# Splitting the z products of a blocked triangular inverse into two 64x64 corners of the array

**Trace summary.** How to read it: one execution, slowest core, us unless ns; L and a number is a source line. 1 busy time by engine, 2 the same in 40 slices (tenths; PEclk the granted TensorE clock), 3 DMA queues, 4 the chain that set the end, 5 groups by cost and what they waited for, 6 DMA issues and landing times.

```text
span 1072.3 us, 27609 instructions
## 1 busy us (share of the span) xinstructions
PE 905.8 (84%) x10768; PEld 840.6 (78%) x10768; DVE 686.0 (64%) x1055; ACT 516.7 (48%) x889; POOL 517.7 (48%) x441
## 2 busy tenths in 40 slices
PE   2568787787878787877889979899899999999998
PEld 1457675676667666757888979889899999999998
DVE  6668999799979999969684481934534333333331
ACT  3557877687868777756442231423422222222220
POOL 4556878687867787626552342524132132122210
PEclk9779999899989999988999999999999999999999
DMA  8002121112121213113202011023210110110000
GB/s 287 2 10 61 33 62 40 56 32 62 32 64 32 62 31 100 45 61 98 87 16 74 1 44 44 15 95 119 81 45 16 30 44 15 29 44 15 29 24 23
DMA packets 36908, 55.13 MB, mean 51 GB/s; under 512 B 6464, under 2 KB 33344, under 8 KB 36800
## 3 DMA queue, kind: packets, MB, share of 16 engines
q1 hardware_dynamic: 36800, 53.59, 15.4%
HBM read 39.42 MB, written 14.16 MB: 50 GB/s over the span
## 4 chain that ended last, share of the span: by engine, by line
PE 38%; issue 23%; POOL 17%; DVE 17%; ACT 3%; POOLq 0%; DMA 0%; DVEq 0%; SPq 0%; ACTq 0%
PE bank L817 11%; PE bank L819 11%; PE bank L818 11%; POOL alo L1754 5%; POOL nat L1745 3%; DVE r L1241 3%; POOL beta_mask L1729 3%; POOL ksq L1724 2%; POOL ub_t L1761 1%; POOL nat L1748 1%; DVE turns L1237 1%; DVE r L1239 1%; DVE turns L1235 1%; DVE z L1249 1%; PE bank L644 1%
## 5 line engine op out<-in xcount | busy, mean ns | idle before, releaser
L1679 ACT ACTIVATE h_hi<-bank 128x384 fp32r<-128x384 f32 x96 | 47.2, 492 | 149.8 <-PE bank L819 149.6
L1055 DVE TENSOR_TENSOR zt<-bank,const 128x512 f16<-128x512 f32 x144 | 98.8, 686 | 27.0 <-PE bank L644 24.8
L1754 POOL TENSOR_TENSOR alo<-wfull,ahi 128x512 f16<-128x512 f32 x96 | 111.3, 1163 | 8.5 <-ACT ahi L1418 7.6
L1367 DVE SCALAR_TENSOR_TENSOR h_lo<-bank,h_hi 128x384 fp32r<-128x384 f32 x96 | 53.3, 556 | 95.5 <-ACT h_hi L1679 95.5
L1418 ACT ACTIVATE trit<-bank 128x512 f16<-128x512 f32 x144 | 85.5, 594 | 34.7 <-PE bank L673 31.8
L817 PE MATMUL bank<-xn_hi,w_hi 128*128 128x384 f32 x288 | 97.0, 337 | 4.4 <-issue 2.5
L817 PE MATMUL bank<-wtok,z 128*128 128x384 f32 x288 | 97.9, 340 | 2.7 <-DVE z L1249 2.6
L818 PE MATMUL bank<-wtok,z 128*128 128x384 f32 x288 | 97.2, 338 | 0.0
L819 PE MATMUL bank<-wtok,z 128*128 128x384 f32 x288 | 97.1, 337 | 0.0
L819 PE MATMUL bank<-xn_hi,w_lo 128*128 128x384 f32 x288 | 97.0, 337 | 0.0
L818 PE MATMUL bank<-xn_lo,w_hi 128*128 128x384 f32 x288 | 96.8, 336 | 0.0
(11 more groups left out here) (168 smaller groups left out, 2847.7 us busy)
## 6 DMA issues: line engine op xcount, KB each, us to landing
kq<-k_tokens SPq DMA_DIRECT2D x24, 192.0 KB, 2.4
kq<-q_tokens SPq DMA_DIRECT2D x24, 192.0 KB, 2.5
vall<-v_tokens SPq DMA_DIRECT2D x4, 1152.0 KB, 12.5
vraw<-v_tokens SPq DMA_DIRECT2D x24, 192.0 KB, 2.7
x_attention<-y_t SPq DMA_DIRECT2D x24, 192.0 KB, 1.9
xn<-x_attention SPq DMA_DIRECT2D x4, 1152.0 KB, 5.6
x_second<-ut SPq DMA_DIRECT2D x24, 192.0 KB, 1.9
x<-x_second SPq DMA_DIRECT2D x8, 576.0 KB, 4.1
```

Source lines behind the costliest of these rows:

```text
L1055: v.tensor_tensor(first_half(zt[lv], lv), compact(bank_z, lv), mask, ALU.mult).then_inc(z_sb, 1)
L1367: v.scalar_tensor_tensor(h_lo[:, f, :], banks[2 + f % 3][:, 0:TB], 0.0, h_hi[:, f, :].bitcast(F32), ALU.max, ALU.subtract).then_inc(hlo_ok, 1)
L1679: a_.activation(h_hi[:, f, :], banks[2 + f % 3][:, 0:TB], ACT.Relu).then_inc(hhi_ok, 1)
L1754: g_.tensor_tensor(alo[o % RING][part], wfull[u % 2][:, :, :], ahi[o % RING][part], ALU.subtract)\
```

**Timings so far.**

| what | value |
|---|---|
| median time | 1068.82 us |
| profiled execution: its own time | 1074.13 us |
| its span | 1072.3 us |
| TensorE matmul, weight load | 905.8 us (84%), 840.6 us (78%) |
| VectorE | 686.0 us (64%) |
| ScalarE, GpSimd | 516.7 us (48%), 517.7 us (48%) |
| mean granted TensorE clock | 0.965 of full speed |
| TensorE instructions | 10768 matmuls, 10768 weight loads |

**Task.**

```python
# q, k, v: [4, 8, 768, 48]   beta: [4, 8, 768]
k_n = k / (norm(k) + 1e-6)
state = zeros(B, H, D, D)
for t in range(S):
    y[:, :, t] = einsum('bhd,bhde->bhe', q[:, :, t], state)
    v_old = einsum('bhde,bhd->bhe', state, k_n[:, :, t])
    state += beta[:, :, t] * einsum('bhd,bhe->bhde', k_n[:, :, t], v[:, :, t] - v_old)
x = moe(y)        # x@w_theta, cos, sin, two token mixes, u + relu(u @ w_ch)
out = moe2(x)     # normalisation, relu(x @ w_ch1) @ w_ch2
```

**Change tried.** In levels 0 to 4 head 0 is formed as before, and it alone has `start=True`. Heads 1 to 7 get two products each: rows 0 to 63 with the first half of the blocks, and rows 64 to 127 with the second half, each with a 64x64 part of `ahi` and 32 columns. Level 5 is as before. The two other corners of these heads are not written any more, so the bank is set to zero once at the start; the mask is zero there.

```diff
                 dst, src = compact(bank_z, lv), first_half(tri[i], lv)
-                for h in range(H):
-                    x = mm(dst[:, h], ahi[i][:, 0, h, :], src[:, h], start=(h == 0), stop=(h == H - 1))
+                if lv == LEVELS - 1:
+                    for h in range(H):
+                        x = mm(dst[:, h], ahi[i][:, 0, h, :], src[:, h], start=(h == 0), stop=(h == H - 1))
+                else:
+                    k = dst.shape[2] // 2
+                    mm(dst[:, 0], ahi[i][:, 0, 0, :], src[:, 0], start=True, stop=False)
+                    for h in range(1, H):
+                        for half in range(2):
+                            rows, blocks = slice(64 * half, 64 * half + 64), slice(k * half, k * half + k)
+                            x = mm(dst[rows, h, blocks], ahi[i][rows, 0, h, rows], src[rows, h, blocks],
+                                   start=False, stop=(h == H - 1))
                 x.then_inc(z_mm, 1)
...
                     v.memset(s_lo[:, :], 0.0).then_inc(pads, 1)
+                    v.memset(bank_z[:, :], 0.0)
                     for lv, x in enumerate(zt):
```

**After the run.** The edit cost 1.3% of the run time.

| kernel | median, us | ratio to before, 95% interval |
|---|---|---|
| before | 1068.82 (2 runs) | |
| with the change | 1083.13 (2 runs: 1080.33 and 1085.93) | 1.0134 [1.0088, 1.018] |

The change makes the kernel slower by about 14.3 us (0.0134 x 1068.82), with an interval of 9.4 to 19.2 us. The profiled execution took 1080.33 us with a span of 1078.5 us, 6.2 us longer than the one before. The two profiles lie closer together than the medians because the profiled execution before took 1074.13 us, 5.3 us above its median, at a mean granted clock of TensorE of 0.965 of full speed; the one with the change had 0.975.

The account below looks back on a forecast made before the run. VectorE was taken as nearest its limit in the attention stage (busy 321.5 of 356 us). Corners +0.14 and shape changes +0.34 us, over 120 bursts, gave 58 us on TensorE; two fifths, about 23 us, gave 1092 us (1068 to 1122).

Parts of the forecast that it names:

- a loss of more than 2%: The whole kernel's outcome called slower, given chance 0.53, against 0.43 for same and 0.04 for faster.
- The price of a shape change: Two shape changes in each z burst: if the array empties, about 0.17 us each, so +0.34 us per burst.
- The price of the corners: In each z burst, fourteen corners 25 ns apart take 350 ns where seven products took 210: +0.14 us.
- strongest way to the other side: In z bursts, paired corners overlap and shape changes hide in idle time: stays at 1069 us; chance of same 0.43.
- The sum on TensorE: Over 120 z bursts in levels 0 to 4, +0.48 us each: 58 us more on TensorE.
- The share on the path: In the attention stage, TensorE's 74 us idle absorb part; two fifths of 58 us reach the path, about 23 us.
- VectorE's idle time with z as its releaser: Before z evictions in the attention stage: of 27.0 us VectorE idles, 24.8 us end with the z product line.

**Why the prediction was right, and where its sum was off.**

**The main cause.** The kernel is slower because z reaches VectorE 0.12 us later in each of 120 bursts, and z is later because TensorE starts the first corner about 0.1 us late after it changes from the 128x128 array to 64x64 corners. VectorE, which is busy for 321.5 of 356 us in the middle of the attention stage before, idles 11.6 us longer ahead of its z evictions in the profile with the change, and the kernel takes 14.3 us more (9.4 to 19.2). Three experiments show it. With only one head split, so that little but the two changes of shape is left, the kernel still lost 9.0 us. With four changes of shape instead of two it lost 29.4 us. And with four plain full-array products ahead of z, which delay z by the same 0.12 us with no change of shape, it lost 11.2 us.

**Direction and range: right, in part by luck.** The prediction was a slowdown to 1092 us, in a range of 1068 to 1122 us; measured were 1083.13 us. It gave most weight, though only just, to a loss of more than 2%; the loss was 1.34%. The range is wide, from no loss to one of 53 us, and the forecast loss of 23 us came from a sum on TensorE more than twice too large, times a share that was guessed.

**The price of a shape change: the right mechanism, too large.** The prediction supposed that the array empties whenever its shape changes and took up to 0.17 us for each. The traces show a start 0.11 to 0.13 us behind the previous one where 0.03 us is usual, so about 0.1 us each, and 0.2 us for a burst and not 0.34. The Trainium skill, "TensorEngine Tiling (Array Packing)", section Tiling Modes, says that a change of the tiling mode drains the array. The trace agrees that a change costs, at about 0.1 us; whether the array is empty by then it does not show.

**The price of the corners: wrong.** The prediction let the corners follow one another no closer than the 25 ns of the 48-column products, one at a time, and so added 0.14 us to a burst. In the changed kernel the two corners of a head start together, 3 to 4 ns apart, and the pairs 32 ns apart, the second pair 52 ns behind the first. Fourteen corners take 0.21 us, as the seven full products did. A corner by itself is slower than the prediction had it: in one corner the products start 32 ns apart, while with 32-column halves on the full array the pitch was 25 ns. That corners overlap was the first half of the prediction's strongest way to the other side, and it came true; the second half, that the shape changes hide in idle time, did not. The same section of the Trainium skill says that tiles run independently of each other; the traces agree for neighbours in different corners, with 3 to 4 ns between their starts.

**The sum on TensorE: 58 us forecast, 26 us measured.** The median hold, the time from the start of a burst to the start of the next work, grew from 0.24 to 0.46 us, 0.22 us and not 0.48; times 120 that is 26 us.

**The share on the path: the step that failed in its reasoning.** The prediction put two fifths of TensorE's added time on the path because idle time would take up the rest. The measured ratio is 14.3 of 26 us, but TensorE's time is the wrong quantity. Seven plain products behind z, which hold TensorE as long as the change does, cost 0.2 us (-1.1 to 1.4), or 0.10 us in each of the chunks that ran at TensorE's full granted clock: the hold behind z is nearly free. What counts is what stands ahead of z's end. The change of shape in front of the corners delays z by about 0.1 us; the one behind them delays only work that hardly anybody waits for. VectorE's idle time with z as its releaser, which the prediction itself quoted, was the place to look. But the delay times 120, about 14 us, is not the loss either, and that it comes so near to 14.3 us is chance. At full clock a chunk, which has five such bursts, took 17.75 us where it took 17.50 us before, so 0.25 us of the 0.6 us of delay in it reach the end. That is 6 us over 24 chunks.

**What stays open.** Where the rest of the 14.3 us comes from is shown only in part. In the profile with the change, three chunks over which TensorE's granted clock had fallen to 0.83 to 0.91 took 1.3 to 1.4 us longer each than before; whether the change makes the clock fall more often is not shown. With 32-column halves on the full array z was 0.14 us later, and the kernel lost only 5.7 us (3.4 to 8.0), although its chunks at full clock grew by as much as with the change, 0.27 us: there nothing was lost beyond them. Why products in one corner start no closer than 32 ns stays open as well.

**What to carry to other kernels.**

Before splitting products into corners of the array, count the changes of shape: here each cost about 0.1 us, as much as three or four 64-column products. Then ask what the corners save between two changes: here a pair of 32-column corners took 32 ns where a full product of 64 columns took 29 ns, so longer stretches of such corners would not have earned the changes back. If corners are used, let neighbours alternate between different corners. When an engine's burst grows, ask separately when its result is complete and how long the engine is held; here the first had most of the price, and extra products placed behind the signal are a cheap way to find out. And before setting a delay times its count against the loss, lay single chunks at the same clock side by side.

**What the runs showed of the hardware.**

- A change between the 128x128 array and 64x64 corners delays the next product's start by about 0.1 us, in both directions: 0.11 to 0.13 us from start to start where 0.03 us is usual. It hardly depends on whether two, six or fourteen corners stand between two changes.
- An upper-left and a lower-right corner product start 3 to 4 ns apart, closer than any two products of the kernel before. In one corner they start 32 ns apart, the second 52 ns behind the first; products of 32 and of 64 columns on the full array start 25 and 29 ns apart. The two overlapping corners wrote to the same PSUM bank, in different partitions.
- A 64x64 corner product of 32 columns still takes 179 ns through the array, against 176 ns for 32 columns on the full array and 193 ns for 64 columns (medians): a smaller corner does not shorten the way through.
- With the change a chunk took 17.75 us at a granted TensorE clock of 1.00 and 18.9 us at 0.91.
